# Fused attention and two expert stages: ScalarE's order at a pair's start, a reduction in place of a binary minimum, and PE's order where the experts begin

**Profile.** How to read it: one execution, slowest core, us unless ns; L and a number is a source line. 1 busy time by engine, 2 the same in 40 slices (tenths; PEclk the granted TensorE clock), 3 DMA queues, 4 the chain that set the end, 5 groups by cost and what they waited for, 6 DMA issues and landing times.

```text
span 1032.4 us, 23426 instructions
## 1 busy us (share of the span) xinstructions
PE 1003.0 (97%) x8111; PEld 707.6 (69%) x8111; DVE 708.8 (69%) x1527; ACT 604.0 (59%) x1357; POOL 383.3 (37%) x435
## 2 busy tenths in 40 slices
PE   8899999999999999989999999998999999999996
PEld 6455556555555555546888888876888888888885
DVE  5888888888888888866599998988857415133111
ACT  5777777777778778744833444354567425244221
POOL 3666556666555555561221222151032111111101
PEclk9999999999999999999999999997999999999998
DMA  4533333233323334121300000053866714211100
GB/s 130 132 90 90 79 81 89 76 85 91 81 71 88 90 81 117 44 84 74 111 22 21 22 21 24 28 194 97 289 220 201 283 43 145 93 42 33 42 22 2
DMA packets 97515, 93.64 MB, mean 91 GB/s; under 512 B 49966, under 2 KB 70446, under 8 KB 97264
## 3 DMA queue, kind: packets, MB, share of 16 engines
q1 hardware_dynamic: 92176, 80.20, 26.3%
q0 software_dynamic: 4000, 11.28, 3.4%
q10 hardware_dynamic: 1216, 0.59, 0.2%
HBM read 74.73 MB, written 11.27 MB: 83 GB/s over the span
## 4 chain that ended last, share of the span: by engine, by line
PE 50%; DVE 2%; issue 0%; ACT 0%; POOL 0%; POOLq 0%; DVEq 0%; ACTq 0%
PE wide_ps L893 10%; PE wide_ps L895 10%; PE wide_ps L894 10%; PE o_ps L893 5%; PE o_ps L895 5%; PE o_ps L894 5%; PE t_ps L1374 2%; PE t_ps L1257 1%; PE wide_ps L1332 1%; DVE junk L1470 1%; PE wide_ps L1391 0%; PE wide_ps L1279 0%; DVE y_lo L1500 0%; DVE x_lo L1641 0%; POOL out L1189 0%
## 5 line engine op out<-in xcount | busy, mean ns | idle before, releaser
L391 POOL TENSOR_SCALAR probs<-probs,raises,recips 128x576 f32<-128x576 f32 x272 | 221.1, 827 | 173.7 <-DVE recips L664 173.7
L637 DVE TENSOR_REDUCE lows<-wide_ps 128x1 f32<-128x576 f32 x288 | 205.3, 753 | 66.4 <-PE wide_ps L523 63.4
L810 ACT ACTIVATE probs<-wide_ps,lows 128x576 f32<-128x576 f32 x272 | 199.1, 737 | 75.0 <-DVE lows L637 74.9
L523 PE MATMUL wide_ps<-kt,qt 64*128 64x288 f32 x1024 | 161.6, 431 | 4.3 <-ACT probs L810 3.0
L523 PEld LDWEIGHTS wide_ps<-kt,qt 64*128 64x128 f32 x1024 | 87.0, 186 | 107.2 <-ACT probs L810 88.5
L562 PE MATMUL pv_ps<-pt,values 128*64 128x512 f32 x576 | 156.5, 622 | 0.1
L1189 POOL DMA_INDIRECT out<-junk,target_rows x25 | 29.4, 1177 | 254.3 <-ACT junk L1912 254.0
L477 PE MATMUL t_ps<-ident,probs 64*128 64x64 f32 x2178 | 117.9, 225 | 3.1 <-DVE pt L671 3.1
L477 PEld LDWEIGHTS t_ps<-ident,probs 64*128 64x128 f32 x2178 | 103.9, 139 | 13.2 <-DVE probs_last L713 3.9
L671 DVE COPY pt<-t_ps 128x512 f32<-128x512 f32 x144 | 98.5, 684 | 13.5 <-PE t_ps L477 12.3
L1735 DVE TENSOR_TENSOR y_lo<-t_ps,y_hi 128x512 fp32r<-128x512 f32 x50 | 32.3, 686 | 92.9 <-ACT y_hi L1905 92.9
(11 more groups left out here) (294 smaller groups left out, 2085.4 us busy)
## 6 DMA issues: line engine op xcount, KB each, us to landing
w_raw_e<-in_moe_w SPq DMA_DIRECT2D x60, 512.0 KB, 5.5
k_raw<-in_k SPq DMA_DIRECT2D x32, 256.0 KB, 2.8
q_raw<-in_q SPq DMA_DIRECT2D x30, 256.0 KB, 3.2
qt<-qx SPq DMA_DIRECT2D x60, 128.0 KB, 2.3
token_rows<-x_rows SPq DMA_DIRECT2D x18, 256.0 KB, 2.0
values<-in_v SPq DMA_DIRECT2D x32, 128.0 KB, 2.7
values<-in_v SPq DMA_DIRECT2D x64, 64.0 KB, 2.6
w_raw<-in_moe_w_in SPq DMA_DIRECT2D x4, 512.0 KB, 5.4
```

What stands on the lines that cost most here:

```text
L391: nc.gpsimd.tensor_scalar(where, where, raises[:, par, s, c:c + 1], recips[:, par, s:s + 1], ALU.mult, ALU.mult).then_inc(norm_done if c e ...
L523: last = nc.tensor.matmul(s_ps[c][:, u, 0:part], qt[par][rows(u), s, :], kt[par][rows(u), int(s > full), columns(c)], start=True, stop=True)
L637: nc.vector.tensor_reduce(lows[:, g % 2, s, c:c + 1], s_ps[c][:, :, 0:part], AX.XY, ALU.max, negate=True).then_inc(low_done[c], 1)
L810: nc.scalar.activation(two_halves(probs(g, s)[:])[:, :, columns(c)], s_ps[c][:, :, 0:part], ACT.Exp, bias=lows[:, g % 2, s, c:c + 1], scal ...
```

**Timings so far.**

| what | value |
|---|---|
| time, median of 3 runs | 1034.8 us (1034.02 to 1036.0) |
| the profiled execution's own time | 1034.4 us |
| its span in the profile | 1032.4 us |
| busy: PE, VectorE, ScalarE, GpSimd | 1003.0, 708.8, 604.0, 383.3 us |
| attention, about | 0 to 476 us |
| dense layer, about | 476 to 692 us |
| routing of the last tiles, about | 692 to 706 us |
| experts, about | 706 to 1024 us |
| PE's granted clock, 690 to 700, 700 to 706, 706 to 710, from 710 on | 0.80, 0.50, 0.54, 1.00 |

**Reference program.**

```python
q_pool = q.reshape(B, H, S // 2, 2, D).mean(axis=3)          # 4, 8, 576, 64; S = 1152
attn = softmax(q_pool @ k.T / sqrt(D))                         # 576 x 1152 for each head
x = (attn @ v).transpose(0, 2, 1, 3).reshape(2304, 512)
h = x @ w_in                                                   # 512 -> 1024
solu = h * softmax(h)
x = ((solu - mean(solu)) / sqrt(var(solu) + 1e-6) * g_ln) @ w_out   # 1024 -> 512
logits = normalised(x) @ normalised(expert_emb).T / tau
expert_idx, gate_w = argmax(logits), softmax(logits)[expert_idx]
out[mask] = gate_w[mask] * (relu(x[mask] @ w1[e]) @ w2[e])      # for each expert e
```

**Modification.** ScalarE's exponential of a pair's last factors (the batch that holds only step 8) moves from the end of that step into the first step of the next pair, behind the copy of the rest's result; the other batches stay. The merged low is taken by a reduction over the last axis, of length 2. In the routing PE takes the first late dot and the second turn of rows ahead of the ranking of the tiles, and ScalarE copies the last rows after one weight chunk in place of two. Where the experts begin PE runs five further products without a reader behind the first turn, and it reads the place of the fourth tile (`t == 3`) a tile sooner.

```diff
--- before.py
+++ after.py
@@ -643,7 +643,7 @@
                 steps = 2 * (len(batches) * g + b)
                 for c in range(2):
                     dve.wait_ge(low_done[c], slots * g + end)
-                nc.vector.tensor_tensor(low[:, par, first:end], lows[:, par, first:end, 0], lows[:, par, first:end, 1],
+                nc.vector.tensor_reduce(low[:, par, first:end], lows[:, par, first:end, :], AX.X,
                                         ALU.min).then_inc(merge_steps, 1)
                 dve.wait_ge(merge_steps, steps + 1)
                 nc.vector.tensor_tensor(below[:, par, first:end, :], low[:, par, first:end].unsqueeze(2).broadcast_to(
@@ -827,6 +827,13 @@
                                      bias=entry.stat[:, 0, NEG_MAX:NEG_MAX + 1], scale=1.0,
                                      accum_out=entry.stat[:, 0, EXP_SUM:EXP_SUM + 1]).then_inc(entry.exp_done, 1)
 
+            def raise_parts(g, b):
+
+                first, end = batches[b]
+                act.wait_ge(merge_steps, 2 * (len(batches) * g + b) + 2)
+                nc.scalar.activation(raises[:, g % 2, first:end, :], below[:, g % 2, first:end, :],
+                                     ACT.Exp).then_inc(raises_done, 1)
+
             def load_first_q(h):
                 act.dma_start(q_raw[:, :, h, :], q_heads[h, 0:main, :].rearrange(
                     "(t p) c -> p t c", p=P)).then_inc(q_in[h], 16)
@@ -849,6 +856,8 @@
                         c, first = place_of(pair)
                         act.wait_ge(pv_rest_done, pair + 1)
                         nc.scalar.copy(x_t[:, c, bass.ds(first + main, rest)], third_ps[:, 0:rest]).then_inc(x_rest_out, 1)
+                    if s == 0 and 1 <= at <= pairs:
+                        raise_parts(at - 1, len(batches) - 1)
                     if at < pairs:
                         exponentials(at, s, 0)
                         if s == 1 and at >= 2:
@@ -865,11 +874,9 @@
                     if has_rest(at, s):
                         copy_rest(at, s)
                     if at < pairs:
-                        for b, (first, end) in enumerate(batches):
-                            if s == end - 1:
-                                act.wait_ge(merge_steps, 2 * (len(batches) * at + b) + 2)
-                                nc.scalar.activation(raises[:, at % 2, first:end, :], below[:, at % 2, first:end, :],
-                                                     ACT.Exp).then_inc(raises_done, 1)
+                        for b in range(len(batches) - 1):
+                            if s == batches[b][1] - 1:
+                                raise_parts(at, b)
                     if (at, s) in x_high_slots:
                         first_high(x_high_slots.index((at, s)))
                     if at == pairs + 1 and s == 1:
@@ -1296,11 +1303,11 @@
                 if live(at - 2):
                     down(at - 2, 1)
 
+            late_dot(0)
+            turn_rows(1)
             pe.wait_ge(routed, late)
             pe.wait_ge(spots_ready, 1)
             rank_tiles(early, late)
-            late_dot(0)
-            turn_rows(1)
             late_dot(1)
             for m in range(late):
                 if m < early:
@@ -1387,10 +1394,14 @@
                                          weights(slot, part + f // 2, cols), f == 0, f == ff_blocks - 1)
                 done.then_inc(down_e_done if second_half else down_e_half_done, 1)
 
-            for i in range(8):
-                nc.tensor.matmul(he_ps[:, 0, :], w_split[:, slot_at(1, 0, 0):slot_at(1, 0, 0) + P],
-                                 w_split[:, slot_at(1, 0, 0):slot_at(1, 0, 0) + BANK], start=True, stop=True)
+            def warm(times):
+                for i in range(times):
+                    nc.tensor.matmul(he_ps[:, 0, :], w_split[:, slot_at(1, 0, 0):slot_at(1, 0, 0) + P],
+                                     w_split[:, slot_at(1, 0, 0):slot_at(1, 0, 0) + BANK], start=True, stop=True)
+
+            warm(8)
             turn_x(0)
+            warm(5)
             now = place_of(0)
             for t in range(slot_tiles + 1):
                 gone = now
@@ -1398,7 +1409,9 @@
                     turn_h(t - 1)
                 if t == 1:
                     pe.wait_ge(tiles_known, 1)
-                if 1 <= t < slot_tiles:
+                if t == 3:
+                    now = third
+                elif 1 <= t < slot_tiles:
                     now = place_of(t)
                 if t < slot_tiles:
                     up_e(t, *now)
@@ -1411,6 +1424,7 @@
                 elif t >= 1:
                     down_e(t - 1, *gone)
                 if t == 2:
+                    third = place_of(3)
                     pe.wait_ge(factors_picked, 1)
                     for m in range(tiles):
                         done = nc.tensor.matmul(factor_ps, row_pick[:, m, :], factor_pick[:, m, :, :], start=(m == 0),
@@ -1850,7 +1864,7 @@
             nc.scalar.copy(x_turned_rows[:, 0, :], turned_rows_ps[0]).then_inc(rows_turned_out, 1)
             act.wait_ge(dots_done, experts * late)
             for c in range(part):
-                if c == part // 2:
+                if c == 1:
                     rows(last)
                     act.wait_ge(rows_turned, 2)
                     nc.scalar.copy(x_turned_rows[:, 1, :], turned_rows_ps[1]).then_inc(rows_turned_out, 1)
```

**Predicted.** PE was taken to bound both changed stretches; attention 0.3 + routing 0.85 + experts' begin 1.0 + early place 0.1 = 2.3 us, so 1032.5 us. Strongest opposite case 1034.9 us, not faster; faster and the same near even.

**Effect.** Change in run time: -0.77%.

| | before | after |
|---|---|---|
| time, median of 6 runs each | 1034.05 us (1033.56 to 1036.0) | 1026.62 us (1025.3 to 1028.19) |
| ratio | | 0.9923, 95% interval 0.9911 to 0.9936 |
| span of the profiled execution | 1032.4 us | 1024.7 us |

The change makes the kernel faster by 0.77%, 7.4 us. The prediction was 1032.5 us, a gain of 2.3 us counted from the 1034.8 us of before's first three runs. So the direction was right and the size was not: the measured gain is more than three times that, and more than four times the 1.5 us that lie between the forecast and the 1034.05 us of before. No case that the prediction spells out lies as low as 1026.6 us.

A forecast was written before the change was run, and what follows sets the result against it.

The forecast's parts named there:

- The first step of the chain: Attention, a pair's start: with ScalarE's copy of the rest's result first, PE goes on about 0.2 us sooner.
- PE gives the 0.2 us back one step later: Attention: the next turns into the same bank wait for the unmoved copy to kt; 0.3 us remain for all pairs.
- The reduction: Attention's merged low: the minimum over an axis costs what the binary operation did.
- The routing: Last rows' copy and turn about 1.3 us sooner; of VectorE's 1.03 us wait for late dots about 0.85 goes.
- The clock term of 1.0 us: Experts' begin: five products fill PE's 1.57 us wait for x_lo; 2.4 GHz at first real product, weighed 1.0 us.

**Why the prediction was wrong.**

**The main cause of the measured gain** is ScalarE's order at the start of a pair. With that order alone the kernel took 1029.7 us beside 1034.6, a ratio of 0.9956 or 4.6 us of the 7.4, and in the traces 13 pairs gain 0.39 us each, 5 us.

**The first step of the chain was right, its size too small.** The prediction had PE go on about 0.2 us sooner once the copy of the rest's result came ahead of the last factors. In the trace the scores of the second step start 0.38 us sooner, counted from the pair's first exponentials (1.25 us in place of 1.63). Before shows an idle time of 0.18 us at PE's first matmul there and of 0.61 us at the weight load ahead of it. The change removed both, and the gain lies between them.

**The step that failed is "PE gives the 0.2 us back one step later".** The turns that it named do stay: they wait for ScalarE's copy of the turned keys to `kt`, 2.60 us behind the first exponentials before and after. The forecast stopped there. But PE had issued the scores of that step before those turns, 0.38 us sooner, and VectorE's lows and ScalarE's exponentials follow scores, not turns. ScalarE's next copy, of the turned queries to `qx`, ends 0.38 us sooner (5.38 us in place of 5.76), and it frees the shared PSUM bank for the turns of the third step, at which PE had waited 0.59 us and now waits 0.22. What was lost at the second step's turns is back for good at the third's. The forecast counted 0.3 us for all pairs; it is 5.

**The link was tested.** In the changed kernel an added ScalarE copy of 0.4 us ahead of the copy to `qx`, in an idle stretch of ScalarE, took the gain of all 13 pairs away: 1032.2 us, 6 us slower than the changed kernel by their ratios, with the second step's scores as early as before the addition.

**The reduction was right: it gives nothing.** Alone it measured a ratio of 0.9995 (0.9984 to 1.0006). It holds VectorE 0.15 us at every call where the binary minimum took up to 0.53, but at places where nobody waited.

**The routing was right in mechanism, and near in size.** The forecast was 0.85 us from the late dots and 0.1 from reading a tile's place early. VectorE's wait of 1.03 us for the dots vanished whole, with 1.1 us gained there between the two traces (0.7 to 1.1 over all traces with the old and the new order). The later ranking of the tiles cost nothing: from there to the first of the eight products without a reader it is 3.12 us before and after. Reading the place early took 0.4 us off the fourth tile, four times the forecast. The routing and the experts' begin alone measured 2.3 us (1.1 to 3.3).

**The clock term of 1.0 us is open in its cause.** The forecast let five added products bring 2.4 GHz at the first real product. The changed kernel's clock did rise before that product, at 698.10. But it rose as the five products began (698.07), and with the old code in that place two of three traces also had it back that early. So part of what the trace of after shows as gain there, up to 1.5 us, is what the execution shown of before had lost by chance. The Trainium skill, "TensorE: Matmul & The Clock Gate", section "What's actually happening", says that the unit which watches PE's activity runs free and does not start anew with the kernel, so that the point of change varies; that the old code had 13.65 us at half in one trace and 6.8 in two agrees with it. Without the five products the whole change measured 0.9934 (0.9915 to 0.9954) beside 0.9923, which shows no difference. Over all executions the kernels with the new routing and the five products have the higher mean clock, 0.9913 beside 0.9898 of the kernels without the five, worth about 0.8 us by the times of before (an estimate). That is near the forecast's 1.0, but whether the five products bring it or the new order ahead of them stays open. The forecast's working also has a slip: five products of 0.47 us are 2.35 us, 0.8 past the wait of 1.57 and not 0.5. In the one trace in which they began at half speed, the first real product started 0.32 us behind the end of x_lo, 0.2 us later than in before.

**What else the two traces differ by is not the change's.** The first exponentials started 0.65 us sooner in the trace of after, ahead of every changed instruction; over the seven traces, all with the same begin, they started between 8.8 and 9.9 us. The 0.62 us at the end of the first pair came in the trace of after and not in two more traces with the same attention code there. And attention's end took 1.0 us longer after, with PE at half speed in it for 6.8 us in place of 3.4, as the same turns show, before and after:

```profile
452.88 0.65 PE L477 MATMUL t_ps<-ident,probs 64*128 64x64 f32 x14 [3.08 <-DVE pt L671]
```

```profile
446.57 1.01 PE L477 MATMUL t_ps<-ident,probs 64*128 64x64 f32 x14 [3.10 <-DVE pt L671]
```

Over the seven traces this stretch goes by the clock and not by the code. It is 1.0 us longer than in before in the two with 6.8 us at half, within 0.3 us of before in three more with 3.4, and 1.2 us shorter in the changed kernel without the five products, whose clock did not fall there.

**What to carry to other kernels.**

When a wait on one engine is removed, follow every instruction that was issued between that wait and the next fixed point, not only the one that is held there: what was issued ahead of the held one moves on, and can free the resource that sets a later wait. A buffer shared in turn by several users makes a ring of such waits, and whether a gain is kept is read at the last wait of the ring, here the third one, not at the next. A small shift per round of a loop is worth its own line in the sum, times the rounds; and where a trace shows the tensor clock at half, a second trace of the same code tells how much of it is the execution's.

**What the runs showed of the hardware.**

A short VectorE operation with two SBUF inputs took long while GpSimd added tensors. The weighting of 128x4 numbers took 1.30 us at the start of a pair, where the median of all weightings is 0.157 us, and ended as GpSimd's second addition did:

```profile
112.39 1.28 POOL L371 TENSOR_TENSOR q_sum<-q_raw 128x512 f32<-128x512 f32 x1
...
112.81 1.30 DVE L657 TENSOR_TENSOR weighted<-raises,sums 128x4 f32<-128x4 f32 x1
...
113.63 0.45 POOL L381 TENSOR_TENSOR tail_sum<-q_tail 128x128 f32<-128x128 f32 x1
```

The Trainium skill, "SBUF — State Buffer", section "SBUF: two separate sides", says that VectorE and GpSimd share a pair of ports under an exclusive lock, and that a VectorE operation with two SBUF inputs is held out by a GpSimd operation that reads SBUF. The 1.30 us agree with that, and so does the merged low: 0.53 us at most with two inputs, 0.16 at most as a reduction of one. No run here changed GpSimd's part, so its cost on the path was not measured.

The same code also ran the begin of its experts with the tensor clock at half for 13.65 us in one trace and for 6.8 in two, with 1.5 us between the times to the end. And the end of attention took 1.2 us less, the same or 1.0 us more with 0, 3.4 or 6.8 us at half in it.
